# Attention, MLP and expert kernel: a reworked head, with TensorE fed zeros while it would wait

## What was changed

The head's q and k are loaded in 64 rows, once, two units to a buffer, and units 0 to 5 are loaded without a wait (before, units 0 to 2); the scores contract over 64 rows at the full scale. ScalarE runs one exponential on a zeroed tile before it needs any. TensorE runs 6 matmuls on a zeroed tile before the first scores and 5 after the second scores. VectorE's weight subtractions come one unit later; the masking and exponentials of unit H (the first unit of the next block) and the split of unit H+1 come ahead of the x tiles.

```diff
--- before.py
+++ after.py
@@ -55,7 +55,6 @@
 VB = KB
 COPY = 32
 VPADS = 4
-PAIR = 0.5 * SCALE
 
 ROW = DM + 2
 REGION = N + P
@@ -213,7 +212,10 @@
             t, end = put(f"pt32_{i}", [P, QB, 2, P], F32, at=end)
             pt32.append(t)
         assert end <= pt_at + 2 * QB * 2 * P * 4
-        raw3 = [raw_qk, raw_qk1, raw_qk2]
+
+
+        pairs = [raw_qk, raw_qk1, raw_qk2, raw_qk1, raw_qk2]
+        raw_head = [pairs[n // 2][D * (n % 2):D * (n % 2) + D, :] for n in range(H + 1)]
 
 
         vpad, end = put("vpad", [P, VPADS, VB, 2, D], F32, at=wset_end - VPADS * 2 * VB * D * 4)
@@ -271,9 +273,8 @@
         wm_lo = sem("wm_lo")
 
         qk_raw = sem("qk_raw")
-        qk_raw1 = sem("qk_raw1")
-        qk_raw2 = sem("qk_raw2")
-        raw3_in = [qk_raw, qk_raw1, qk_raw2]
+        head_in = [sem(f"head_in{n}") for n in range(H + 1)]
+        exp_loaded = sem("exp_loaded")
         vpad_in = [sem(f"vpad_in{i}") for i in range(VPADS)]
         v_raw = sem("v_raw")
         vs_raw = sem("vs_raw")
@@ -390,9 +391,10 @@
         @block.sync
         def _(sp):
             def load_head_qk(n):
-                if n >= 3:
-                    sp.wait_ge(scored, 3 * (n - 2))
-                sp.dma_start(raw3[n % 3][:, :], qk_in[n:n + 1].rearrange("a p c -> p (a c)")).then_inc(raw3_in[n % 3], 16)
+
+                if n >= 6:
+                    sp.wait_ge(scored, 3 * (n - 3))
+                sp.dma_start(raw_head[n], qk_in[n:n + 1, 0:D, :].rearrange("a p c -> p (a c)")).then_inc(head_in[n], 16)
 
             def load_head_v(n):
                 if n >= VPADS:
@@ -401,7 +403,10 @@
                     vpad_in[n % VPADS], 16)
 
             def load_qk(n):
-                sp.wait_ge(qk_lo, n - H - 1)
+                if isinstance(n, int) and n == H + 1:
+                    sp.wait_ge(scored, 6)
+                else:
+                    sp.wait_ge(qk_lo, n - H - 1)
                 sp.dma_start(raw_qk[:, :], qk_in[bass.ds(n, 1)].rearrange("a p c -> p (a c)")).then_inc(qk_raw, 16)
 
             def load_v(n):
@@ -420,17 +425,18 @@
 
             load_head_qk(0)
             load_head_qk(1)
+            load_head_qk(2)
             load_head_v(0)
-            load_head_qk(2)
+            load_head_qk(3)
             load_head_v(1)
             load_mlp(0)
-            load_head_qk(3)
             load_vs(0)
+            load_head_qk(4)
             load_head_v(2)
-            load_head_qk(4)
+            load_head_qk(5)
+            load_mlp(1)
             load_head_v(3)
-            load_mlp(1)
-            load_head_qk(5)
+            load_qk(H + 1)
             load_head_qk(6)
             load_mlp(2)
             load_head_qk(7)
@@ -438,7 +444,6 @@
             load_head_qk(8)
             load_head_v(5)
             load_head_v(6)
-            load_head_qk(9)
             load_head_v(7)
             load_head_v(8)
             load_v(9)
@@ -711,8 +716,8 @@
             def scores_all(m):
 
                 first = m < H
-                src = raw3[m % 3]
-                pe.wait_ge(raw3_in[m % 3], 16 * (m // 3) + 16)
+                src = raw_head[m]
+                pe.wait_ge(head_in[m], 16)
                 if m >= 2:
                     pe.wait_ge(exped, 3 * (m - 1))
                 for q in range(QB):
@@ -830,10 +835,19 @@
                     mm = pe.matmul(dst, ones_b[:, :], seen[:, :], start=False, stop=True)
                 mm.then_inc(rank_done, 1)
 
+            def keep_warm(count):
+
+                for i in range(count):
+                    pe.matmul(sbk[:, 0:P], xsum[:, 0, 0:P], xsum[:, 0, P:2 * P], start=True, stop=True)
+
             def head():
-                pe.wait_ge(filled, 4 if n_sink else 2)
+                pe.wait_ge(filled, 1)
+                keep_warm(6)
+                pe.wait_ge(filled, 6 if n_sink else 4)
                 for m in range(3):
                     scores_all(m)
+                    if m == 1:
+                        keep_warm(5)
                 pe.wait_ge(ident_ready, 1)
                 transpose_p(0, 0, sa)
                 for u in range(H):
@@ -1046,7 +1060,7 @@
                     act.dma_start(mlp_stage[:, k % STAGED, :], w_mlp[k]).then_inc(wm_in[k % STAGED], 16)
 
             def split_qk(m):
-                act.wait_ge(qk_raw, 16 * (m - H + 3))
+                act.wait_ge(qk_raw, 16 * (m - H))
                 act.wait_ge(scored, 3 * m)
                 nc.scalar.activation(qk[:, :], raw_qk[:, :], ACT.Copy).then_inc(qk_hi, 1)
 
@@ -1062,14 +1076,14 @@
 
             def exps_all(m):
                 act.wait_ge(masked, 3 * m + 3)
-                nc.scalar.activation(nmax[:, m % 2, :], rmax[:, m % 2, :], ACT.Copy, scale=-PAIR).then_inc(nmax_ready, 2)
+                nc.scalar.activation(nmax[:, m % 2, :], rmax[:, m % 2, :], ACT.Copy, scale=-SCALE).then_inc(nmax_ready, 2)
                 if m >= 2:
                     act.wait_ge(transposed, m - 1)
                     act.wait_ge(psk_ready, m - 1)
                 act.wait_ge(nmax_ready, 2 * m + 2)
                 for q in range(QB):
                     nc.scalar.activation(sc[m % 2][:, q, :], triple[m % 2][:, q, P:P + SC], ACT.Exp,
-                                         bias=nmax[:, m % 2, q:q + 1], scale=PAIR,
+                                         bias=nmax[:, m % 2, q:q + 1], scale=SCALE,
                                          accum_out=rsum[:, m % 2, q:q + 1]).then_inc(exped, 1)
 
             def exps(m, par, tiles):
@@ -1138,6 +1152,9 @@
                 nc.scalar.activation(expz[:, :], zsum[:, :], ACT.Exp, scale=-1.0).then_inc(exp_ready, 1)
 
             def head():
+                act.wait_ge(filled, 2)
+                nc.scalar.activation(expz[:, :], esum[:, :], ACT.Exp).then_inc(exp_loaded, 1)
+                act.wait_ge(exp_loaded, 1)
                 exps_all(0)
                 split_vs(0)
                 exps_all(1)
@@ -1149,15 +1166,16 @@
                         exps_all(u + 2)
                     if u in HEAD_PIECES:
                         mlp_weights_hi(HEAD_PIECES[u])
-                    if u - 1 in HEAD_PIECES:
-                        load_piece(HEAD_PIECES[u - 1] + STAGED)
+                    if u - 2 in HEAD_PIECES:
+                        load_piece(HEAD_PIECES[u - 2] + STAGED)
+                    if u == H - 2:
+                        split_qk(H + 1)
                 sinks(0, tb)
-                split_qk(H + 1)
+                exps_all(H)
                 for c in range(KC - 1):
                     x_out(0, c, 0)
                 act.wait_ge(sink_pv, KC)
                 nc.scalar.activation(xt[0][0][:, KC - 1, :], sbk[:, 0:BT], ACT.Copy).then_inc(x_hi, 1)
-                exps_all(H)
 
             def weights_hi(e, par, q):
                 if isinstance(e, int) and e < 2:
@@ -1477,6 +1495,8 @@
                 dve.sem_inc(pos_ready, 1)
 
             def head():
+                dve.memset(xsum[:, 0, 0:2 * P], 0.0).then_inc(filled, 1)
+                dve.memset(esum[:, :], 0.0).then_inc(filled, 1)
                 for i in range(2):
                     dve.memset(triple[i][:, 0, 0:P], NEG).then_inc(filled, 1)
                     if n_sink:
@@ -1488,11 +1508,13 @@
                 normalise(0, 0)
                 split_vs(0)
                 for u in range(H - 1):
-                    if u + 2 < H:
-                        merge_all(u + 2)
+                    if u + 2 == H:
+                        dve.wait_ge(masks_ready, 2)
+                    merge_all(u + 2)
                     normalise(u + 1, (u + 1) % 2)
-                    if u in HEAD_PIECES:
-                        mlp_weights_lo(HEAD_PIECES[u])
+                    if u - 1 in HEAD_PIECES:
+                        mlp_weights_lo(HEAD_PIECES[u - 1])
+                split_qk(H + 1)
                 sinks(0, tb)
                 x_whole(0, 0, up[0])
                 x_whole(0, 1, up[1])
@@ -1505,9 +1527,6 @@
                 dve.wait_ge(x_lo, KC)
                 dve.sem_inc(x_all, 1)
                 dve.sem_inc(x_sum, 2)
-                dve.wait_ge(masks_ready, 2)
-                merge_all(H)
-                split_qk(H + 1)
                 normalise(H, 0)
 
             def weights_lo(e, par, q):
```

## What the kernel has to compute

```python
# q, k, v: (4, 8, 768, 64); window 128, 4 sink keys
scores = q @ k^T / sqrt(64)
keep = (key < 4) | ((0 <= query - key) & (query - key < 128))
a = softmax(where(keep, scores, -1e9));  attn = a @ v       # 8 heads of 64 -> 512
x  = attn as (3072, 512)
h  = maximum(x @ w_in, 0);  x2 = (h * h) @ w_out            # 512 -> 2048 -> 512
e  = argmax(x2 @ w_gate)                                    # 1 of 8 experts per token
y  = gate * sigmoid * (maximum(x2 @ w1[e], 0) @ w2[e])      # 512 -> 1024 -> 512
```

## The kernel as it stood

| | |
|---|---|
| measured | 1125.71 us, median of 3 runs (1125.51 to 1126.05) |
| the profiled execution | 1126.6 us, span 1125.1 us |
| TensorE busy | 1081.4 us (96%) |
| VectorE busy | 686.9 us (61%) |
| ScalarE busy | 545.3 us (48%) |
| TensorE busy, 0 to 80 us | 60.49 us |
| granted clock, 10 to 15 us, 50 to 60 us | 0.66, 0.72 |
| DMA share, 5 to 10 us, 10 to 15 us | 1.04, 0.93 |
| longest waits of TensorE, 0 to 160 us | 4.9 us on the first load of q and k; 3.0 us on exponentials |

### Profiler output for the unedited kernel

The page is one execution under the profiler, slowest core; times in us unless marked ns, Lnnn a source line. Parts: engine busy times, 40 slices in busy tenths (PEclk is TensorE's granted clock), DMA queues, the critical chain, the costliest instruction groups (busy, mean ns, idle before and its releaser), DMA issues.

```text
span 1125.1 us, 18063 instructions
## 1 busy us (share of the span) xinstructions
PE 1081.4 (96%) x5820; PEld 938.6 (83%) x5821; DVE 686.9 (61%) x1607; ACT 545.3 (48%) x1303; POOL 277.5 (25%) x448
## 2 busy tenths in 40 slices
PE   5799999999999999999999999999999999999995
PEld 4689899899989889989989989887787787777883
DVE  4688867776777776787776754654645223752221
ACT  4576664555564655465556433433634223542221
POOL 3433232423232333242333220104212001301000
PEclk9899999999999999999999999999999999999997
DMA  8335212221222121222131104316655111811110
GB/s 261 119 121 177 69 48 65 81 64 44 69 76 65 53 93 44 74 71 64 44 102 43 49 33 176 120 48 237 251 191 192 47 37 52 315 35 47 37 35 22
DMA packets 44489, 106.03 MB, mean 94 GB/s; under 512 B 10302, under 2 KB 17342, under 8 KB 44416
## 3 DMA queue, kind: packets, MB, share of 16 engines
q1 hardware_dynamic: 29760, 54.47, 16.2%
q0 software_dynamic: 11632, 39.62, 9.6%
q10 hardware_dynamic: 3024, 11.01, 2.9%
HBM read 89.85 MB, written 16.29 MB: 94 GB/s over the span
## 4 chain that ended last, share of the span: by engine, by line
PE 80%; DVE 9%; ACT 4%; issue 4%; DMA 1%; POOL 0%; SPq 0%; DVEq 0%; ACTq 0%; POOLq 0%
PE triple L783 21%; PE triple L797 20%; PE triple L996 13%; PE triple L973 12%; PE triple L754 3%; PE double L708 3%; PE double L812 2%; PE triple L743 1%; PE double L983 1%; PE triple L951 1%; PE triple L983 1%; DVE r L1405 1%; PE double L805 1%; ACT wset L1168 1%; DVE xsum L1396 1%
## 5 line engine op out<-in xcount | busy, mean ns | idle before, releaser
L783 PE MATMUL triple<-xthi,wset 128*128 128x384 f32 x1024 | 290.2, 343 | 0.7 <-DVE xtlo L1400 0.5
L797 PE MATMUL triple<-wset,h2hi 128*128 128x512 f32 x768 | 247.7, 403 | 1.5 <-DVE h2lo L1407 1.5
L783 PEld LDWEIGHTS triple<-xthi,wset 128*128 128x128 f32 x1024 | 189.1, 189 | 5.9 <-DVE xtlo L1400 3.1
L996 PE MATMUL triple<-wset,eht 128*128 128x512 f32 x672 | 175.2, 403 | 1.0 <-DVE eht L1531 1.0
L783 PE MATMUL triple<-xtlo,wset 128*128 128x384 f32 x512 | 173.6, 339 | 0.0
L973 PE MATMUL triple<-wset,ext 128*128 128x512 f32 x672 | 167.1, 397 | 0.0
L797 PEld LDWEIGHTS triple<-wset,h2hi 128*128 128x128 f32 x768 | 136.7, 189 | 24.7 <-DVE h2lo L1407 2.0
L797 PE MATMUL triple<-wset,h2lo 128*128 128x512 f32 x384 | 151.6, 395 | 0.0
L1124 ACT ACTIVATE r<-triple 128x384 f32<-128x384 f32 x128 | 62.4, 487 | 183.0 <-PE triple L783 182.7
L973 PEld LDWEIGHTS triple<-wset,ext 128*128 128x128 f32 x672 | 124.2, 188 | 26.2
L996 PEld LDWEIGHTS triple<-wset,eht 128*128 128x128 f32 x672 | 121.8, 189 | 27.5 <-issue 3.6
(11 more groups left out here) (192 smaller groups left out, 1655.8 us busy)
## 6 DMA issues: line engine op xcount, KB each, us to landing
raw_qk<-qk SPq DMA_DIRECT2D x64, 454.0 KB, 3.3
stage<-w_exp POOLq DMA_DIRECT2D x48, 512.0 KB, 5.7
xg<-expert_rows SPq DMA_DIRECT2D x29, 257.0 KB, 2.7
raw_v<-v SPq DMA_DIRECT2D x55, 128.0 KB, 2.3
mlp_stage<-w_mlp ACTq DMA_DIRECT2D x13, 512.0 KB, 3.9
stage<-w_exp SPq DMA_DIRECT2D x8, 512.0 KB, 6.5
stage<-w_exp ACTq DMA_DIRECT2D x8, 512.0 KB, 3.8
raw_vs<-vs SPq DMA_DIRECT2D x8, 256.0 KB, 3.2
```

The costliest lines, as they stand in the source:

```text
L783: mm = pe.matmul(up[j % 2][:, 0:BT], w_in[:, a, j // 2, c, P * (j % 2):P * (j % 2) + P], xt[par][b][:, c, :], start=c == 0 and (a, b) == P ...
L797: mm = pe.matmul(acc[q][:, :], h2[a][:, j % 2, P * q:P * q + P], w_out[:, b, j, :], start=j == 0 and (a, b) == PASSES[0], stop=j == NJ - 1 ...
L996: mm = pe.matmul(yps[:, :], eht[a][:, P * c:P * c + P], w2[par][:, b, c, :], start=c == 0 and (a, b) == PASSES[0], stop=c == FC - 1 and (a ...
```

## Timing with the edit

About level: a run takes 0.19% less time than it did.

The changed kernel takes 1122.7 us, median of 20 runs (1120.6 to 1127.1), against 1125.6 us for the kernel before (20 runs, 1123.5 to 1126.5): a ratio of 0.9981, 95% interval 0.9975 to 0.9987. It is 2.9 us faster, not the 11 us forecast. Its times also spread over 6.4 us, where those of the kernel before spread over 3.

What follows compares the result with a forecast made beforehand. The prediction took a serial chain from load to normalisation, not TensorE, to bound the head. Start 4, middle 4, seam 2.3 plus 1.5 gave about 11.5 us, less perhaps one for transfers and ScalarE waits: 1114.7 us, range 1110.5 to 1119.0.

Steps and rivals of the forecast that it cites:

- The start brings 4 us: Head's start: first scores 0.6 us earlier, 1.28 us table load off the chain, zeros 1.2 us each time; 4 us.
- The zeros return 1.2 us each time: Head's start: TensorE was cold twice, so matmuls on zeros should return about 1.2 us each time.
- The middle brings 4 us: Head, units 0, 2 and 4: subtracting weights one unit later frees VectorE's masks, 1.3 us per recurrence, 4 us.
- The seam brings 3.8 us: Unit H before the x tiles: TensorE's 2.27 us wait goes (2.3 us), plus 1.5 us from less low clock behind it.
- 64-row loads land sooner: Head's start: first load half as large, first scores about 0.6 us earlier; loads landing no sooner was part of the 1128.5 us case.
- The rest shifts as a whole: Rest of the kernel, after the seam: it shifts as a whole.
- The sum: Whole change: the gains at start, middle and seam sum to about 11.5 us, of which about one may be lost.

## Review

### Why the prediction was wrong

**The main cause.** The forecast was 11 us, the gain 2.9. The change made the waits of the head shorter, and TensorE at half clock became what limits it. The changed kernel's matmuls on zeros raised the clock, but a load that the kernel before had waited for only 0.24 us (the sink values, landing at 11.6 us) stood in ScalarE's program before the second exponentials; TensorE idled 1.95 us on them and then ran about 10 us at half clock, busy all the time from 15 to 25 us. With that wait moved two units later the kernel took 1117.9 us, 4.8 less than the changed kernel's 1122.7. The same move without the zeros took 1122.0, and leaving only the zeros out 1122.2. So each of the two is worth nothing that the runs can tell without the other, and about 4 to 5 us with it. The interval of the 1117.9 us (0.9925 to 0.9951 of the kernel before, 5 runs) lies clear of those of the other three (the lowest is 0.9961).

**"The start brings 4 us": the step that failed first.** The forecast added the earlier first load, the table load and the zeros, and let the rest of the head move with them. The single terms were there in part. The first scores began 0.5 us earlier (0.6 forecast), but that was a good draw: over six traces with the 64-row loads they began at 4.41 to 4.79 us, over two with the 128-row loads at 4.78 and 4.94, so 0.2 us in the mean. The table load of 1.28 us left the chain, and the scores of unit 2 ended 2.9 us earlier. What was missed is what ends the next wait. In the kernel before the sink values landed at 11.8 us, and ScalarE stood only 0.24 us for them (0.92 us in the kernel with the same head and only the seam changed): a load that was just in time. The forecast moved everything behind it by 4 us and left that load where it was. It landed 0.2 us earlier, and the nmax of unit 1 moved by 0.2 us. By unit 3 the gain was gone: its scores ended 0.3 us later than before. With the split of the sink values moved two units later, the nmax of unit 1 came at 9.95 us, and the scores of unit 3 began 2.7 us earlier than in the kernel before.

**"The zeros return 1.2 us each time".** The first time what they returned changed from run to run: the first twelve score matmuls took 2.98 us in the changed kernel and 2.25, 3.31 and 3.35 in three others whose programs are the same up to there; without the zeros they took 3.35 and 4.07, and in the kernel before 3.85. The second time it was right: unit 2's scores took 1.33 us instead of 2.50. But the clock fell again at the next wait, for longer than it ever did in the head of the kernel before (10.3 us against 3.4), and the sum had no such term. The last wait does not tell when the clock falls: with the sink values' wait moved, it fell at 16.3 us, while TensorE was busy, after waits of at most 0.44 us since the first scores, and in the kernel before a wait of 1.61 us, which ended at 21.38, left it at 1.00. The Trainium skill, on the page "TensorE: Matmul & The Clock Gate", section "Part 1: The HAM clock gate", says that the throttled state is the default, that activity releases it, and that the moment varies from run to run. The traces agree as to the two levels (groups of 2.50 and 1.33 us), and the 2.25 to 3.35 us for the same program agree as to the moment. The single times also spread more once the head had changed: over 5 to 12 us in four sets of 12 to 20 runs (4.7 in the one without zeros), against about 3 us in every set of the kernel before; in the two smaller sets with the wait moved it was 3.4 us (5 runs) and 2.6 us (8 runs, no zeros). The traces do not show that a busy TensorE is soon released: without the zeros it was busy nearly all the time from 10 us and stayed at half clock until 27.

**"The middle brings 4 us".** This term was the one for VectorE's weight subtractions, which stood before the masks in units 0, 2 and 4. The wait went as forecast: VectorE's mask of unit 3 started 3.0 us earlier. What failed is the premise that TensorE is not the limit in the head. From 25 to 35 us of the changed kernel, at full clock, TensorE was busy 5.00 of 5.00 us, and the units went by at 2.9 us each (26.04, 28.94, 31.84 us), 5.8 a pair against 6.75 for the last pairs before, so 0.95 a pair there and not 1.3. The kernel before took 19.9 us from the scores of unit 2 to those of unit H, and six units of 2.9 us are 17.4: an estimate of 2.5 us for the most that the middle could give even at full clock. And it came into the half-clock stretch, where three groups of 2.50 us cost about 1.2 us more each than at full clock, 3.5 us in all. The scores of unit H started at 31.8 us after and 31.6 before. The kernel with the head's parts and without the seam took 1126.4 us, ratio 1.0009, interval 0.9999 to 1.0018: of the 8 us forecast for start and middle, none came.

**"The seam brings 3.8 us".** (The exponentials of unit H ahead of the x tiles, 2.3 us for TensorE's wait and 1.5 for its clock behind it.) Right in kind, too high in size. Put alone into the kernel before it brought 2.4 us (1123.3 us; interval of the ratio 0.9967 to 0.9988, or 1.4 to 3.7 us). In the traces the way from the first hidden step to the second shrank from 10.6 to 6.85 us. The 2.4 us are nearly all of the 2.9 us measured.

**"64-row loads land sooner".** Only the first did, and by little: it took 3.2 to 3.6 us to land in the traces with 64 rows, 3.6 and 3.7 with 128. The two q and k loads issued from 6 to 9 us took 7.4 us to land (median), where those before had taken 4.8. Half the bytes per load did not empty the full queue faster: from 6 to 9 us it moved 0.77 MB in 765 packets, where it had moved 1.04 MB in 793. Whether the small packets of the v loads, the 64-row targets or the new order of the loads hold it, no run tells.

**"The rest shifts as a whole".** Right: from the end of the second hidden step to the end there were 1068.9 us before and 1069.1 after. Over all eight traces it was 1068.2 to 1069.9, so what two traces differ by in the head is good to about 1.7 us for the whole time.

**The sum.** Its parts, 4, 4 and 3.8 us, are 11.8; the prediction has 11.5, and 11.0 in the forecast time. With the wait moved and the zeros in, the kernel was 7.8 us faster than the kernel before (1117.9 against 1125.7). So the wait and the clock behind it account for 4.8 of the 8.1 us that were missed. The other 3 us fit the sizes of the middle and the seam, and the 3.4 us at half clock that this kernel still had at the seam; no run parts these.

**What stays open.** The profiled run was 2 us under the changed kernel's median, and only profiled runs have a trace. The kernel with the head's parts alone was also profiled 1.9 us under its median. That the others had longer half-clock stretches fits the spread, but is not shown. Seven more matmuls on zeros in the 1.95 us wait, with the wait left in, gave 1121.1 us in 12 runs from 1116.3 to 1128.6: the clock held through the scores of unit 3 and fell at about 15.7 us, and whether they help is open. Seam alone (-2.4) and head alone (+0.8) add to -1.6, the whole is -2.9; the gap is of the size of the intervals.

### What to carry to other kernels

When a chain is shortened, list every load and every in-order wait that was satisfied just in time: here a wait of 0.24 us on a transfer became the new limit, as the transfer did not move with the chain. Put work that is needed late (here the split of the sink values) late in the program of an in-order engine.

Matmuls on zeros can be worth nothing as long as a later wait stands: here they brought nothing with the wait in place (1122.7 us with, 1122.2 without), and 4.1 us with the wait gone. A clock gain is to be forecast for the whole stretch, with the case in which it does not hold, and read over many runs.

When the waits of a serial chain are removed one by one, add up what each engine has to do per step: that sum (2.9 us a unit of TensorE here) is the floor, and no term of the forecast may go below it.

### What the runs showed of the hardware

- TensorE can be busy nearly all the time and stay at half clock: about 10 us in the changed kernel, and from 10 to 27 us without the zeros (busy 4.79 to 5.00 of every 5 us).
- In the two traces without zeros the granted clock reads 1.00 up to 45 us, although groups of six took 2.50 us until 27 and 21 us and 1.36 us later: the durations are those of the half clock.
- The same program, up to and with the first twelve score matmuls, spent 2.25, 2.98, 3.31 and 3.35 us on them in four traces.
- From 6 to 9 us, with the queue full (share above 1.00 in both), the kernel with 64-row loads in a new order moved a quarter fewer bytes per us (255 against 348 GB/s) in 4% fewer packets. The cause was not isolated.
